# Attention ahead of two mixture layers: own step lists for the first pair of heads with products of zeros in them, z in two places, the layer's weights loaded piece by piece, and a factor copy written as a product

### What does this kernel compute?

```python
# attention with a memory: B=2, H=8, S=576, D=64, f32
a = softmax(causal(q @ k.T / 8)); local = a @ v
q_p = phi(q)                      # elu(q) + 1 = min(exp(q), 1) + relu(q)
mem_out = (q_p @ M_prev) / ((q_p * z_prev).sum(-1) + 1e-6)
g = sigmoid(beta)                 # one per head
x = g * mem_out + (1 - g) * local # -> (1152, 512)
x = softplus(x @ w_in) @ w_out    # 512 -> 2048 -> 512
# eight experts (512 -> 1024 -> 512), weighted by 8 Sinkhorn steps on softmax logits
```

### Which lines change?

- Each engine gets a list of its own for pair 0 (`PE_FIRST` and so on). In it `first` 3 and 4 stand behind other steps, `qk` 3, `exp` 2 to 5 and `max` 2, 3 ahead of them. `awake` issues two matmuls of zeros into `ps_o`, six times. The steps of the shared lists change their order: on PE `prep` 0, 1, 2 move up and `pt` 2 goes ahead of `qk` 6, on ACT, DVE and POOL the answering steps, `phi` 1 on DVE goes behind `max` 3, `weights` on POOL ahead of `eps` 5 and `split` 1.
- `z_nat` has two places with a semaphore each; its DMA is issued ahead of k, behind `times_z` of the pair before the last.
- The 4 MB of w_in and w_out come as 256 KB and 256 KB per pair (rows of 512 B and of 2 KB), at the end of each `load_pair`, and SP's hardware loop is written out.
- `keep` is made by a multiplication with ones.
- `keep_awake` is six and four matmuls on all 128 rows. The setup tile `mask` shares its bytes with `prob`.

```diff
--- before.py
+++ after.py
@@ -18,27 +18,50 @@
 
 
 PE_STEPS = [
-    ("qk", 2), ("first", 3), ("first", 4), ("memory", -1), ("prep", 0), ("qk", 3), ("values", (-1, 0)),
-    ("values", (-1, 1)), ("prep", 1), ("qk", 4), ("pt", 0), ("pt", 1), ("values", (-1, 2)), ("values", (-1, 3)),
-    ("prep", 2), ("values", (-1, 4)), ("qk", 5), ("qk", 6), ("pt", 2), ("pt", 3), ("prep", 3), ("memory", 0),
-    ("pt", 4), ("pt", 5), ("values", (0, 0)), ("values", (0, 1)), ("prep", 4), ("pt", 6), ("pt", 7),
+    ("qk", 2), ("prep", 0), ("memory", -1), ("qk", 3), ("values", (-1, 0)), ("prep", 1), ("values", (-1, 1)),
+    ("qk", 4), ("pt", 0), ("pt", 1), ("prep", 2), ("values", (-1, 2)), ("values", (-1, 3)), ("values", (-1, 4)),
+    ("qk", 5), ("pt", 2), ("qk", 6), ("pt", 3), ("prep", 3), ("memory", 0), ("pt", 4), ("pt", 5),
+    ("values", (0, 0)), ("values", (0, 1)), ("prep", 4), ("pt", 6), ("pt", 7),
+]
+PE_FIRST = [
+    ("qk", 2), ("awake", 0), ("qk", 3), ("awake", 1), ("awake", 2), ("first", 3), ("awake", 3), ("qk", 4),
+    ("first", 4), ("prep", 0), ("pt", 0), ("pt", 1), ("prep", 1), ("awake", 4), ("awake", 5), ("memory", 0),
+    ("pt", 2), ("prep", 2), ("qk", 5), ("pt", 3), ("qk", 6), ("pt", 4), ("pt", 5), ("prep", 3), ("values", (0, 0)),
+    ("pt", 6), ("values", (0, 1)), ("prep", 4), ("pt", 7),
 ]
 ACT_STEPS = [
...
+    ("exp", 2), ("exp", 3), ("parts", -1), ("item", 0), ("phi", 0), ("relu", 0), ("exp", 4), ("exp", 5),
+    ("item", 1), ("exp", 6), ("exp", 7), ("parts", 0), ("exp", 8), ("item", 2), ("parts", 1), ("weights", 0),
+    ("x", -1), ("parts", 2), ("parts", 3), ("item", 3), ("parts", 4), ("parts", 5), ("exp", 9), ("exp", 10),
+    ("item", 4), ("x", 0), ("parts", 6),
+]
+ACT_FIRST = [
+    ("exp", 2), ("exp", 3), ("exp", 4), ("exp", 5), ("first", 3), ("phi", 0), ("weights", 0), ("first", 4),
+    ("relu", 0), ("exp", 6), ("item", 0), ("parts", 0), ("exp", 7), ("parts", 1), ("item", 1), ("exp", 8),
+    ("parts", 2), ("item", 2), ("parts", 3), ("parts", 4), ("exp", 9), ("item", 3), ("parts", 5), ("exp", 10),
+    ("parts", 6), ("x", 0), ("item", 4),
 ]
 DVE_STEPS = [
...
+    ("max", 2), ("parts", -1), ("item", 0), ("sum", 1), ("max", 3), ("phi", 1), ("sum", 2), ("item", 1), ("max", 4),
+    ("phi", 3), ("sum", 3), ("parts", 0), ("parts", 1), ("item", 2), ("sum", 4), ("x", -1), ("parts", 2),
+    ("parts", 3), ("max", 5), ("item", 3), ("parts", 4), ("parts", 5), ("max", 6), ("item", 4), ("x", 0),
+    ("sum", 5), ("parts", 6),
+]
+DVE_FIRST = [
+    ("max", 2), ("max", 3), ("first", 3), ("max", 4), ("first", 4), ("sum", 1), ("phi", 1), ("item", 0),
+    ("parts", 0), ("sum", 2), ("parts", 1), ("sum", 3), ("item", 1), ("phi", 3), ("sum", 4), ("parts", 2),
+    ("parts", 3), ("item", 2), ("max", 5), ("parts", 4), ("max", 6), ("item", 3), ("parts", 5), ("parts", 6),
+    ("item", 4), ("sum", 5), ("x", 0),
 ]
 POOL_STEPS = [
...
+    ("eps", 1), ("norm", 1), ("norm", 2), ("norm", 3), ("eps", 2), ("phi", 2), ("norm", 4), ("eps", 3), ("norm", 5),
+    ("eps", 4), ("phi", 4), ("norm", 6), ("norm", 7), ("norm", 8), ("split", 0), ("weights", 0), ("eps", 5),
+    ("split", 1), ("norm", 9),
+]
+POOL_FIRST = [
+    ("eps", 1), ("norm", 1), ("norm", 2), ("norm", 3), ("eps", 2), ("phi", 2), ("eps", 3), ("norm", 4), ("norm", 5),
+    ("eps", 4), ("norm", 6), ("norm", 7), ("phi", 4), ("norm", 8), ("split", 0), ("weights", 0), ("eps", 5),
+    ("split", 1), ("norm", 9),
 ]
 
 
@@ -127,7 +150,7 @@
         mem_nat, o = at_("mem_nat", o, [P, P])
         mem_h, o = at_("mem_h", o, [P, 2, P], F32R)
         mem_l, o = at_("mem_l", o, [P, 2, P], F32R)
-        z_nat, o = at_("z_nat", o, [P, P])
+        z_nat, o = at_("z_nat", o, [P, 2, P])
         phi_e, o = at_("phi_e", o, [P, NJ, P])
         phi_w, o = at_("phi_w", o, [P, NJ, P])
         qh, o = at_("qh", o, [P, 2, NT * P], F32R)
@@ -138,6 +161,7 @@
         kl, o = at_("kl", o, [P, 2, S], F32R)
         qph, o = at_("qph", o, [P, 2, S], F32R)
         qpl, o = at_("qpl", o, [P, 2, S], F32R)
+        mask, _ = at_("mask", o, [P, P])
         prob, o = at_("prob", o, [P, POFF[8] + NJ * P])
         pth, ptl = [], []
         for g in range(G):
@@ -159,7 +183,6 @@
         eps6, o = at_("eps6", o, [P, NJ, 2])
         nrm_i, o = at_("nrm_i", o, [P, NJ, 2])
         nrm_g, o = at_("nrm_g", o, [P, NJ, 2])
-        mask, o = at_("mask", o, [P, P])
         idle, o = at_("idle", o, [P, P], F32R)
 
 
@@ -271,6 +294,7 @@
         ld_beta = sem("ld_beta")
         gates = sem("gates")
         ld_q, ld_k, ld_v, ld_m = sem("ld_q"), sem("ld_k"), sem("ld_v"), sem("ld_m")
+        ld_z = [sem("ld_z_0"), sem("ld_z_1")]
         ld_w1, ld_w2, ld_g = sem("ld_w1"), sem("ld_w2"), sem("ld_g")
         stored = sem("stored")
 
@@ -417,6 +441,9 @@
                 if first:
                     load_heads(q_nat, q3, pair, ld_q)
                 else:
+                    sp.wait_ge(phi_z, pair)
+                    sp.dma_start(z_nat[:, pair % 2, :], z3[:, pair * P:(pair + 1) * P].broadcast_to([P, P]))\
+                        .then_inc(ld_z[pair % 2], 16)
                     sp.wait_ge(t_ready, 5 * pair + 3)
                 load_heads(k_nat, k3, pair, ld_k)
                 if not first:
@@ -430,17 +457,14 @@
                 for h in range(2):
                     sp.dma_start(mem_nat[h * D:(h + 1) * D, h * D:(h + 1) * D],
                                  m3[bass.ds(2 * pair + h, 1), :, :].rearrange("o p d -> p (o d)")).then_inc(ld_m, 16)
-                if first:
-                    return
-                sp.wait_ge(phi_z, pair + 1)
-                sp.dma_start(z_nat[:, :], z3[:, bass.ds(pair * P, P)].broadcast_to([P, P])).then_inc(ld_m, 16)
-
-            load_pair(0, True)
-            load_pair(1)
-            sp.dma_start(raw1[:, :, :], w1_dram(moe_w_in[:, 0:FS])).then_inc(ld_w1, 16)
-            sp.dma_start(raw2[:, :, :], w2_dram(moe_w_out[0:FS, :])).then_inc(ld_w2, 16)
-            with sp.Fori(2, NP) as p:
-                load_pair(p)
+                if pair:
+                    sp.wait_ge(ld_w1, 16 * pair)
+                cols = slice(pair * P, (pair + 1) * P)
+                sp.dma_start(raw1[:, :, cols], w1_dram(moe_w_in[:, cols])).then_inc(ld_w1, 16)
+                sp.dma_start(raw2[:, pair, :], moe_w_out[cols, :]).then_inc(ld_w2, 16)
+
+            for pair in range(NP):
+                load_pair(pair, pair == 0)
 
             def reload(stage, src1, src2):
 
@@ -523,12 +547,12 @@
 
                 pool.sem_inc(pool_settled, 1)
 
-            def times_z(pair):
+            def times_z(pair, half):
                 pool.wait_ge(phi_done, pair + 2)
-                pool.wait_ge(ld_m, 48 * pair + 48)
+                pool.wait_ge(ld_z[half], 8 * (pair - half) + 16)
                 pool.wait_ge(phi_nrm, 4 * pair + 1)
                 pool.tensor_tensor(phi_w[:, :, :], phi_e[:, :, :],
-                                   z_nat[:, :].unsqueeze(1).to_broadcast([P, NJ, P]), ALU.mult).then_inc(phi_z, 1)
+                                   z_nat[:, half, :].unsqueeze(1).to_broadcast([P, NJ, P]), ALU.mult).then_inc(phi_z, 1)
 
             def scale_phi(pair):
                 pool.wait_ge(phi_nrm, 4 * pair + 8)
@@ -542,7 +566,7 @@
 
                     pool.wait_ge(o_ready, G * pair + 2)
                     pool.wait_ge(ld_v, 48 * pair + 48)
-                    pool.wait_ge(ld_m, 48 * pair + 48)
+                    pool.wait_ge(ld_m, 32 * pair + 32)
                     settled()
                     pool.tensor_scalar(vh[:, half, :, 0::2, :], v_nat[:, :, :].rearrange("p j (h d) -> p j h d", h=2),
                                        1.0, 0.0, ALU.mult, ALU.add).then_inc(v_split, 1)
@@ -571,12 +595,15 @@
                                    ALU.mult, ALU.mult).then_inc(s_norm, 1)
 
             def body(pair, half, first, more):
-                for what, t in POOL_STEPS:
+                for what, t in (POOL_FIRST if first else POOL_STEPS):
                     if what == "norm":
                         for block_ in block_at(t, 9, pair, half, first, more):
                             norm(*block_)
                     elif what == "phi" and more and t in (2, 4):
-                        {2: times_z, 4: scale_phi}[t](pair + 1)
+                        if t == 2:
+                            times_z(pair + 1, 1 - half)
+                        else:
+                            scale_phi(pair + 1)
                     elif what == "eps":
                         for block_ in block_at(t, NS, pair, half, first, more):
                             eps(*block_)
@@ -589,7 +616,7 @@
                     elif what == "split" and more:
                         split_v(t, pair + 1, 1 - half)
 
-            times_z(0)
+            times_z(0, 0)
             eps(0, 0, 0)
             pool.wait_ge(gates, 4)
             scale_phi(0)
@@ -677,7 +704,7 @@
             b2 = beta.rearrange("(o n) -> o n", o=1)
             for b in range(B):
```

(55 more changed lines are left out.)

### What did one profiled run look like?

How to read it: one execution, slowest core, us unless ns; L and a number is a source line. 1 busy time by engine, 2 the same in 40 slices (tenths; PEclk the granted TensorE clock), 3 DMA queues, 4 the chain that set the end, 5 groups by cost and what they waited for, 6 DMA issues and landing times.

```text
span 1138.7 us, 21639 instructions
## 1 busy us (share of the span) xinstructions
PE 1110.6 (98%) x7106; PEld 1009.6 (89%) x7106; DVE 711.8 (63%) x1359; ACT 500.8 (44%) x1126; POOL 435.1 (38%) x487
## 2 busy tenths in 40 slices
PE   5899999999999999999999999999999999999998
PEld 3788899999999788898999989989999899898997
DVE  5689954354356877756666566665666656666564
ACT  4588766576566432443323333233332333333331
POOL 4788830000032442433534335343353433534421
PEclk8899999999999999999999999999999999999999
DMA  3522122002001011111011110111101111011001
GB/s 88 181 55 67 37 75 74 0 1 75 1 0 56 20 31 44 57 38 57 19 56 55 37 55 18 55 55 37 55 18 55 55 37 55 20 54 56 19 8 76
DMA packets 62126, 52.78 MB, mean 46 GB/s; under 512 B 32256, under 2 KB 49664, under 8 KB 62080
## 3 DMA queue, kind: packets, MB, share of 16 engines
q1 hardware_dynamic: 61648, 52.13, 15.2%
q10 hardware_dynamic: 432, 0.07, 0.0%
HBM read 49.83 MB, written 2.36 MB: 46 GB/s over the span
## 4 chain that ended last, share of the span: by engine, by line
PE 91%; DVE 4%; issue 1%; SPq 1%; DMA 1%; POOL 1%; ACT 0%; DVEq 0%; POOLq 0%; ACTq 0%
PE ps_y L1437 39%; PE ps_h L1437 26%; PE ps_g L1437 17%; PE ps_o L1437 3%; PE ps_s L1451 1%; PE ps_p L1475 1%; SPq L410 1%; DVE zl L1198 1%; PE ps_y L1667 1%; PE ps_s L1437 0%; DVE keep L1037 0%; DVE nrm L1039 0%; SPq L412 0%; DMA k_nat<-in_k_dram 0%; PE ps_t L1429 0%
## 5 line engine op out<-in xcount | busy, mean ns | idle before, releaser
L862 ACT ACTIVATE zh<-h 128x256 fp32r<-128x256 f32 (+1 forms) x256 | 112.4, 444 | 332.3 <-POOL h L640 133.4
L1437 PE MATMUL ps_y<-w2c_h,zh 128*128 128x512 f32 x512 | 202.3, 395 | 0.2 <-DVE zl L1198 0.2
L1437 PE MATMUL ps_y<-w2c_l,zh 128*128 128x512 f32 x512 | 201.8, 394 | 0.0
L1437 PE MATMUL ps_y<-w2c_h,zl 128*128 128x512 f32 x512 | 199.3, 389 | 0.0
L635 POOL TENSOR_TENSOR h<-u,p 128x256 f32<-128x256 f32 (+1 forms) x64 | 56.9, 890 | 354.5 <-DVE u L1175 354.5
L1198 DVE SCALAR_TENSOR_TENSOR zl<-h,zh 128x256 fp32r<-128x256 f32 (+1 forms) x256 | 171.2, 673 | 7.2 <-ACT zh L862 5.1
L1437 PEld LDWEIGHTS ps_y<-w2c_h,zl 128*128 128x128 f32 x512 | 96.2, 188 | 21.9
L1437 PEld LDWEIGHTS ps_y<-w2c_h,zh 128*128 128x128 f32 x512 | 96.5, 189 | 13.9 <-DVE zl L1198 0.4
L1437 PEld LDWEIGHTS ps_y<-w2c_l,zh 128*128 128x128 f32 x512 | 96.6, 189 | 11.8
L1325 DVE SCALAR_TENSOR_TENSOR acc<-ps_y,weight,acc 128x512 f32<-128x512 f32 x112 | 82.1, 741 | 37.2 <-PE ps_y L1437 37.2
L640 POOL TENSOR_TENSOR h<-h,p 128x256 f32<-128x256 f32 (+1 forms) x64 | 61.0, 952 | 100.9 <-DVE h L1186 100.9
(11 more groups left out here) (241 smaller groups left out, 3069.4 us busy)
## 6 DMA issues: line engine op xcount, KB each, us to landing
rc<-in_moe_w_dram SPq DMA_DIRECT2D x64, 512.0 KB, 3.7
raw<-in_moe_w_in_dram SPq DMA_DIRECT2D x2, 2048.0 KB, 9.4
raw<-in_moe_w_out_dram SPq DMA_DIRECT2D x2, 2048.0 KB, 11.5
out_dram<-acc SPq DMA_DIRECT2D x9, 256.0 KB, 2.0
q_nat<-in_q_dram SPq DMA_DIRECT2D x16, 128.0 KB, 2.5
k_nat<-in_k_dram SPq DMA_DIRECT2D x16, 128.0 KB, 2.4
v_nat<-in_v_dram SPq DMA_DIRECT2D x16, 128.0 KB, 2.4
z_nat<-in_z_prev_dram SPq DMA_DIRECT2D x7, 64.0 KB, 3.0
```

The source lines that it names most:

```text
L862: act.activation(z_place(u, quarter, 0), rows, ACT.Relu).then_inc(e_hi, 1)
L1437: last = pe.matmul(dst, a[x], b[y], start=start and i == 0, stop=stop and i == 2)
```

### What were the times without the change?

| | |
|---|---|
| median of 3 runs | 1140.24 us (1139.82 to 1141.48) |
| the profiled execution, own time | 1140.57 us |
| its span | 1138.7 us |
| attention, to the first product of the second part | 0 to 155.45 us |
| second and third part | 155.45 to 1138.7 us |
| PE, DVE, ACT, POOL busy, share of the span | 98%, 63%, 44%, 38% |

### What happened to the run time?

Faster: a run takes 1.3% less time than it did.

| | before | after |
|---|---|---|
| median | 1140.03 us (4 runs) | 1125.76 us (1125.23 to 1126.82, 4 runs) |
| ratio | | 0.9874, 95% interval 0.9857 to 0.9891 |
| span of the profiled execution | 1138.7 us | 1123.4 us |

The change is 14.3 us faster by the medians, 15.3 by the two profiled spans; forecast were 16.8. The profiled execution took 1125.23 us where 1123.8 were forecast. That lies inside the range, on the side of less.

A forecast was written before the change was run, and what follows sets the result against it. TensorE, 91% of the chain, was taken as the bound, with time to gain only where it idles or runs at low clock. 5.2 + 5.7 + 5.6 + 0.3 = 16.8 us off 1140.57 gives 1123.8; range 1119.5 to 1130.5.

The forecast's parts named there:

- The stage: From 163.59 us on, 975.11 of 1138.7 us: the change leaves this stretch as it is.
- The pieces: Body 1: loads in pieces let q land before 34 us; gain 5.2 us, bounds 4.2 and 5.6, no cost elsewhere.
- z in two places: Bodies 1 to 6: earlier z and new order gain 0.95 us each, 5.7 in all, bounds 0 and 6.9; TensorE then bounds.
- The slower rival: Pieces clog SP's queue in front of every pair's k and q: 1152.5 us, 2%.
- My ordering of what is late next: Middle bodies: TensorE idles for the reduction, low parts of the probabilities, then the tail of k; 1.0 us of 16.45.
- The rival that the middle bodies do not move: Middle bodies: another wait takes the place of z, 5.7 us lost, 1129.5 us; 15%.
- The first body: Body 0: new lists, POOL the bound, bring qk 2 of pair 1 from 38.10 to 32.5; gain 5.6 us, bounds 2.5 and 7.
- the zeros: Body 0: twelve matmuls of zeros cost nothing, or up to 3 us if the clock were to stay low.
- The clock there: Rival for body 0: the clock falls again behind the last zeros, 3 us lost, 1126.8 us; 15%.
- The factor copy: Product in place of the copy of 3 columns on DVE: gain 0, bounds 0 and 0.4 us per body.
- The last body: Last body loses its wait of 0.25 us for xl as prep and memory change places: gain 0.3 us.

The follow-up runs named there:

- b_pieces: Kernel before with the first half of w_in and w_out loaded in 256 KB pieces per pair, nothing else of the change: 1137.83 us, ratio 0.9974.
- b_two_z: Kernel before with z in two places, its DMA ahead of k and SP's loop written out, old step lists and 2 MB loads: 1135.30 us, ratio 0.9957.
- a_old_order: Changed kernel with the shared step lists of before for pairs 1 to 7; first pair's lists, two z places and pieces stay: 1127.15 us.
- b_both: Kernel before with z in two places and the pieces, old step lists, the copy, no zeros in the bodies: 1128.16 us, ratio 0.9892.
- experiments 8 and 12: Changed kernel: 8 with GpSimd's parts of v and M_prev made earlier, 1125.31 us; 12 also with a_more_zeros' edit, VectorE's sum 1 and ScalarE's weights moved, 1125.63 us.
- a_copy: Changed kernel with the factor copy as a tensor_copy again, in place of the product with ones: 1125.89 us.
- a_split_early: Changed kernel with GpSimd's parts of v and M_prev of pair 0 made earlier, in place of behind the first norm: 1125.31 us.
- experiment 7: Changed kernel without the twelve products of zeros in the first body: 1127.61 us.
- a_more_zeros: Changed kernel with ten groups of zeros in the first body in place of six, first memory product ahead of prep 3: 1125.59 us.

### Why was the prediction right, and where it was not?

**The stage.** That the second and third part stay: right to 0.03 us.

**The pieces.** Body 1 was to lose 5.2, and 0.95 more with z: 6.15. It lost 6.19, and `b_pieces` shows that the 2 MB loads are what did it. Right in size and mechanism in the changed kernel. Wrong was the sentence that the pieces cost nothing: I had looked at k, q and SP's time, and not at z, whose landing they delay. With a single z that costs 0.56 us in the mean of the middle bodies, 2.8 in all, nearly half of body 1's 6.0; z in two places hides it. The slower rival, that the pieces clog SP's queue, fell: k for pair 2 takes 0.93 us for two issues.

**z in two places.** 0.95 a body was forecast for six bodies, 0.97 measured in bodies 2 to 6. `b_two_z` and `a_old_order` split it: 0.78 for z, 0.2 for the order. The bound, TensorE's own time, held: 77.38 busy of 77.38. My ordering of what is late next (the reduction, then the low parts, then the tail of k) fits that no wait is left, but no run tests it by itself. The rival that the middle bodies do not move fell. What the step left out is body 0, where the same z of the next pair was late by 2.2 us; I read the waits from 59.75 on for z, and the first body's own only for TensorE.

**The first body.** This is the term that failed, in its reason and in its size. I forecast 5.6 us and got 4.50 less the 0.19 of a later start, and I gave all of it to the new lists. `b_both` gives 3.1 of it to z and the loads, with the old lists. The lists and zeros have 1.4 in the profiled runs (21.00 to 19.56). In the medians, `b_both` to `a_old_order`, which differ in the first pair's lists and the zeros and hardly in the rest, is 1.0 (1128.16 to 1127.15). So it is in part luck that this term came near: a gain that the sum didn't have stood in for most of the one it had. The step named GpSimd as the bound and worked out 33.1 us for the next `qk` 2 from its rows (33.2 with the gaps of 1.0 that its own difference gives). It came at 33.79. I took 32.5, that is I left the estimate from the rows for a better one. And GpSimd was only one of three engines at the same place: moved ahead by 2 us it waited for VectorE, and with all three moved together the body got only 0.4 shorter (experiments 8 and 12).

**The clock there.** The prediction had it as a rival with 3 us: the clock falls again in the first body. In part this is so. In the profiled run of the changed kernel it did not fall in the first body; it was low ahead of it, from 8.3 to 11.7 us, where it had been at full speed in the kernel before. In the first body of `a_copy` it was low from some 24 to 28 us, and the body took 20.28:

```profile
25.00:27.00 2.00, 2.00 (x8) 1.80 (x7) 1.06 (x3) 1.53 (x3) 1.81 (x4) 0.50 0.66 185
```

That is 0.7 us over the changed kernel's. In `a_split_early` a fall of the same length, from 14.4 us on, went with 19.78, only 0.2 over, though GpSimd's list is another there. The zeros, which the sum had at no cost and no gain, are worth 1.9 us by the medians (experiment 7), but they don't rule out a long stretch at 1.2 GHz: `a_more_zeros` had one of 6.7 us. Nor was TensorE idle before it fell in the kernel before, as the prediction reads it: from 10.00 to 14.90 us it was busy for 3.31 of 4.90.

The mean clocks of the runs do not settle it either. The four runs of the changed kernel have 0.997 or 0.998 and lie up to 1.6 us apart, the lower clocks with the longer times; those of `a_copy` have the same two values the other way round. `b_both` has one run at 1.000, and it is the slowest of its four (1128.81, the others 1127.67 to 1128.61 at 0.995). What sets whether and when the clock falls, and how much of a run's time it explains, stayed open.

**The factor copy.** Forecast at 0, measured at 0.1 us within the spread; that the product waits for GpSimd as well as the copy does was borne out.

**The last body.** Forecast 0.3, measured 0.01. TensorE still waits 0.25 us for `xl` at 136.36, as it did at 151.68. The wait stands ahead of `memory` 0, which needs `xl` of the group that the last `values` of the pair before ended. The steps that changed places are `prep` 0 and `memory` -1; between those `values` and `memory` 0 the last body has the same two `pt` in both lists.

**The total.** 16.8 was forecast, 15.3 came in the spans: 1.3 too much for the first body with its start, 0.3 for the last, and nothing in the rest.

### What carries over to other kernels?

A load that is cut in pieces has to be checked against every small load that it is now issued beside, not only against the large ones: here two edits that gave 2.6 and 5.1 us alone gave 12.4 together, and the changed kernel with one of them undone, z's early place, was slower than before. Where a wait is found in the steady part, look for the same wait in the first round, under its own name in the engine's waits. And a first round that several engines fill to the same length does not get shorter by freeing one of them; when the steady part has its bound engine busy for all of its time, what another order can give is only there.
